# Empty tile steps at every seventh step, and two buffers between the two products of the experts

**Profiler page.** How to read it: one execution, slowest core, us unless ns; L and a number is a source line. 1 busy time by engine, 2 the same in 40 slices (tenths; PEclk the granted TensorE clock), 3 DMA queues, 4 the chain that set the end, 5 groups by cost and what they waited for, 6 DMA issues and landing times.

```text
span 1158.3 us, 22010 instructions
## 1 busy us (share of the span) xinstructions
PE 1114.6 (96%) x6635; PEld 931.1 (80%) x6636; DVE 586.6 (51%) x708; ACT 383.0 (33%) x533; POOL 411.5 (36%) x396
## 2 busy tenths in 40 slices
PE   7996989999999999999999999599999999999998
PEld 6885968888888888888888887588888888888887
DVE  5887866465664755746456474543522314141120
ACT  4776144344342433424434343211111112121111
POOL 5440166446362551643746365322110203010000
PEclk9998899999999999999999999799999999999999
DMA  9889468668577685775768878321111102110001
GB/s 339 280 278 381 137 160 206 170 164 204 157 204 175 155 219 120 195 199 138 191 163 207 179 180 203 93 73 54 55 55 37 55 37 55 55 37 24 13 10 64
DMA packets 217205, 165.72 MB, mean 143 GB/s; under 512 B 178528, under 2 KB 180192, under 8 KB 217120
## 3 DMA queue, kind: packets, MB, share of 16 engines
q1 hardware_dynamic: 191776, 89.45, 29.5%
q0 software_dynamic: 17744, 61.61, 19.7%
q10 hardware_dynamic: 7632, 13.90, 3.3%
HBM read 95.19 MB, written 28.31 MB: 107 GB/s over the span
## 4 chain that ended last, share of the span: by engine, by line
PE 90%; DMA 5%; DVE 2%; issue 1%; ACT 1%; SPq 1%; POOL 0%; DVEq 0%; POOLq 0%; ACTq 0%
PE A_ps L1307 9%; PE A_ps L1309 9%; PE A_ps L1308 9%; PE H_ps L1307 8%; PE H_ps L1309 8%; PE H_ps L1308 8%; PE Y_ps L1307 8%; PE Y_ps L1308 8%; PE Y_ps L1309 8%; DMA hTp<-hp 3%; PE O_ps L1229 2%; PE S_ps L1204 2%; PE X_ps L1309 1%; PE X_ps L1308 1%; PE C_ps L1309 1%; PE C_ps L1308 1%
## 5 line engine op out<-in xcount | busy, mean ns | idle before, releaser
L514 POOL TENSOR_TENSOR wL<-raw,wH 128x1024 f32 (+1 forms) x65 | 168.9, 2598 | 113.9 <-ACT wH L742 105.6
L1307 PE MATMUL A_ps<-x2TH,wH 128*128 128x512 f32 (+1 forms) x456 | 175.5, 385 | 2.9 <-DVE x2TL L1115 2.9
L1049 DVE COPY hc<-hTp 128x2048 uint16<-128x2048 uint16 x55 | 109.0, 1982 | 130.8 <-DMA hTp<-hp 130.8
L1307 PE MATMUL Y_ps<-wH,hTH 128*128 x424 | 166.2, 392 | 7.3 <-issue 5.6
L1308 PE MATMUL A_ps<-x2TL,wH 128*128 128x512 f32 (+1 forms) x456 | 173.2, 380 | 0.0
L1309 PE MATMUL A_ps<-x2TH,wL 128*128 128x512 f32 (+1 forms) x456 | 173.2, 380 | 0.0
L1307 PE MATMUL H_ps<-wH,xTH 128*128 (+1 forms) x424 | 166.5, 393 | 3.7 <-DVE xTL L1037 3.6
L1309 PE MATMUL H_ps<-wH,xTL 128*128 (+1 forms) x424 | 165.7, 391 | 0.0
L1308 PE MATMUL Y_ps<-wL,hTH 128*128 x424 | 165.7, 391 | 0.0
L1309 PE MATMUL Y_ps<-wH,hTL 128*128 x424 | 165.7, 391 | 0.0
L1308 PE MATMUL H_ps<-wL,xTH 128*128 (+1 forms) x424 | 165.6, 391 | 0.0
(11 more groups left out here) (216 smaller groups left out, 1610.6 us busy)
## 6 DMA issues: line engine op xcount, KB each, us to landing
raw<-weights POOLq DMA_DIRECT2D x66, 512.0 KB, 4.5
y_rows<-ys ACTq DMA_DIRECT2D x53, 256.0 KB, 2.4
vS<-vW SPq DMA_DIRECT2D x24, 520.0 KB, 4.3
qs<-qT SPq DMA_DIRECT2D x24, 256.0 KB, 5.3
out<-raw SPq DMA_DIRECT2D x24, 256.0 KB, 2.0
kB<-kW SPq DMA_DIRECT2D x12, 446.0 KB, 5.8
x_rows<-x_front SPq DMA_DIRECT2D x16, 256.0 KB, 7.5
raw<-weights SPq DMA_DIRECT2D x6, 512.0 KB, 6.3
```

Source lines behind the costliest of these rows:

```text
L514: pool.tensor_tensor(wL[:, bass.ds(at, CH)], src, wH[:, bass.ds(at, CH)].bitcast(F32), ALU.subtract).then_inc(w_split, 1)
L1049: dve.tensor_copy(hc[:].bitcast(U16).rearrange("p k (c two) -> p two k c", two=2), hTp[:].rearrange("p (two k) c -> p two k c", two=2)).th ...
L1307: mm(out_, xH, wH_, start=first, stop=False)
```

**Timings so far.**

- median of three runs: 1158.7 us
- profiled execution: 1159.86 us, span 1158.3 us
- PE busy: 1114.6 us (96%)
- DVE, ACT, POOL busy: 586.6, 383.0, 411.5 us
- granted TensorE clock, mean: 0.982
- stores of result tiles (y_rows<-ys): 53
- DMA hTp<-hp on the chain that ended last: 3%

**Computes.**

```python
def reference(**a):
    x = chunked_attention(q, k, v, mem_k, mem_v)      # 4 batches, 8 heads, 768 rows, head width 64
    x = x.transpose(0, 2, 1, 3).reshape(3072, 512)

    logits = x @ w_gate + log1p(exp(x @ w_noise)) * noise     # 8 experts
    top2, top2_w = two_best(logits), softmax_of_two_best(logits)
    out = zeros(3072, 512)
    for e in range(8):
        for k in range(2):
            mask = top2[:, k] == e
            h = maximum(x[mask] @ w1[e], 0)                   # 512 -> 1024
            out[mask] += top2_w[mask, k, None] * (h @ w2[e])  # 1024 -> 512

    h = maximum(maximum(out @ u1, out @ u2), out @ u3)        # 512 -> 768, three times
    return h @ u_out                                          # 768 -> 512
```

**Modification.** The empty steps no longer lie at the end. A step t with t % 7 == 6 can be empty (6, 13, ..., 48); `least(t)` says from how many tiles on it is used, and the late ones become empty first. With 53 tiles the empty steps are 41 and 48, and steps 53 and 54 hold tiles. The tables that map rows, tiles and experts to steps are shifted on VectorE by a few small operations. `hp` and `hTp` get two buffers each. h_join(t+2) moves one step later (it is now h_join(t+1) of the same loop pass, ahead of hT_low), and xTH_copy and xT_low stand ahead of hTH_relu and hT_low. Small operations that count the stores needed by the first gathers move from the end of VectorE's loop to ahead of it. The rows of the first tokens are gathered into other buffers, their first combination moves from GpSimd to VectorE, which first splits one chunk of weights, and the 28 small transposes between X_ps and C_ps are gone. Branches in TensorE's program now stand at every seventh step, and TensorE's loop has three passes of 14 steps.

```diff
-SURE = TOPK * U // 2 * 2
+GAP = 7
+SURE = (TOPK * U - 3) // 2 * 2
...
-        hTp = sb("hTp", [P, 2 * FK, P], U16, sc)
+        hTp = [sb(f"hTp{i}", [P, 2 * FK, P], U16, sc) for i in range(2)]
         hc = sb("hc", [P, FK, P], F32, sc)
-        hp = sb("hp", [P, 2 * F], U16, sc)
...
-        g_more = [sb(f"g_more{i}", [P, D], F32, sc) for i in range(4)]
+        hp = [sb(f"hp{i}", [P, 2 * F], U16, sc) for i in range(2)]
...
             transpose_x(2, 1, 0, third=True)
-            transpose_h(0, True)
-            with sp.Fori(0, (T - 3) // 2) as i:
+            transpose_h(0, 0, True)
+            transpose_x(3, 1, 1)
+            transpose_h(1, 1, True)
+            with sp.Fori(0, (T - 5) // 2) as i:
                 for j in range(2):
-                    transpose_x(2 * i + 3 + j, i + 1, 1 - j)
-                    transpose_h(2 * i + 1 + j)
-            for t in range(T - 2, T):
-                transpose_h(t)
+                    transpose_x(2 * i + 4 + j, i + 1 + j, j)
+                    transpose_h(2 * i + 2 + j, j)
+            transpose_x(T - 1, (T - 3) // 2, 0)
+            for t in range(T - 3, T):
+                transpose_h(t, t % 2)
 
...
-
-            def stored(counts, lowest):
-                for j in range(2):
-                    n = pool.value_load(counts[0:1, j:j + 1], min_val=lowest, max_val=16 * (T // 2 + 1))
-                    pool.wait_ge(y_stored[j], n)
-                    apart()
...
-            pool.tensor_scalar(b, b, wt[:, 1, 0:1], None, ALU.mult).then_inc(ab_weighed, 1)
-            pool.tensor_scalar(a, a, wt[:, 0, 0:1], None, ALU.mult).then_inc(ab_weighed, 1)
-            pool.wait_ge(ab_weighed, 2)
-            pool.tensor_tensor(a, a, b, ALU.add).then_inc(x2_first, 1)
-            gather_first_rows(2)
-            gather_first_rows(3)
             for j in range(2):
                 pool.wait_ge(xT_landed[j], 16 * ((T + 1 - j) // 2))
+                apart()
+            gather_first_rows(2)
+            pool.wait_ge(x_joined, T)
+            gather_first_rows(3)
             pool.wait_ge(xTL_ready, T)
-            stored(nstored_i, 16 * (NE // 2))
+            for j in range(2):
...
             high_first(4)
             high_first(5)
 
-            def first_planes(t, j):
+            def first_planes(t, r, j, first=False):
                 act.wait_ge(l1_half, t + 1)
-                act.wait_ge(hT_landed, 16 * t)
-                act.copy(hp3[:, :, 0:F // 2], H_bits[j][:, :, 0:F // 2]).then_inc(h_first, 1)
...
                 hTH_relu(1 + j, 1 - j)
-                xTH_copy(3 + j, 1 - j)
                 high_due(2 + j)
                 y_out(j, 0, j, True)
 
             with act.Fori(0, (SURE - 2) // 2) as i:
                 for j in range(2):
...
+            to_gap = small[:, 6, 0:1]
+            step(ts(to_gap, small[:, 1, NE - 1:NE], -float(GAP), float((GAP - 1) * (T + 1)), ALU.mult, ALU.add))
             step(tt(R[12][:], inc[:], BACK, ALU.add))
...
+            step(dve.tensor_copy(slot_l[:], slot_f[:]))
+            step(ts(col_i[:], slot_l[:], 7, None, ALU.arith_shift_right))
             KU = TOPK * U
             cflat = "p k u -> p (k u)"
-            dve.tensor_copy(col_b[:], col_i[:].rearrange(cflat))
             step(dve.tensor_copy(col_f[:], col_i[:]))
+            step(ts(shift_i[:, 0], col_f[:].rearrange(cflat), to_gap, 43.0, ALU.add, ALU.mult))
+            step(ts(shift_i[:, 1], shift_i[:, 0], 8, None, ALU.arith_shift_right))
+            stt(out=col_b[:], in0=shift_i[:, 1], scalar=0.0, in1=col_f[:].rearrange(cflat), op0=ALU.max, op1=ALU.add)
             step(stt(out=row_b[:], in0=col_f[:].rearrange(cflat), scalar=-float(P), in1=slot_f[:].rearrange(cflat),
                      op0=ALU.mult, op1=ALU.add))
             dve.wait_ge(const_step, 10)
...
             dve.wait_ge(r_table, 1)
             ts(tokidx[:], G_ps[:, 0:T], float(MID), None, ALU.add).then_inc(r_done, 1)
-            tstart = small[:, 2]
+            step(ts(small[:, 3], tend, -1.0, None, ALU.add))
+            step(ts(small_i[:, 0:2], small[:, 2:4], to_gap, 43.0, ALU.add, ALU.mult))
+            step(ts(ends_i, small_i[:, 0:2], 8, None, ALU.arith_shift_right))
+            step(stt(out=small[:, 4:6], in0=ends_i, scalar=0.0, in1=small[:, 2:4], op0=ALU.max, op1=ALU.add))
+            step(ts(small[:, 7], small[:, 5], 1.0, None, ALU.add))
+            tstart, tend = small[:, 4], small[:, 7]
 
             def all_tiles(row):
                 return row.unsqueeze(1).to_broadcast([P, T, NE])
...
                 dve.wait_ge(xTH_ready, t + 1)
                 dve.tensor_tensor(xTL[j][:], xc[:], xTH[j][:].bitcast(F32), ALU.subtract).then_inc(xTL_ready, 1)
 
-            def second_planes(t, j, first=False):
+            def second_planes(t, r, j, first=False):
                 dve.wait_ge(l1_done, t + 1)
                 if not first:
-                    dve.wait_ge(hT_landed, 16 * t)
-                dve.tensor_copy(hp3[:, :, F // 2:F], H_bits[j][:, :, F // 2:F]).then_inc(h_second, 1)
...
-            def h_join(t, first=False):
-                dve.wait_ge(hT_landed, 16 * (t + 1))
+                    dve.wait_ge(hT_landed[j], 16 * r)
+                dve.tensor_copy(hp3[j][:, :, F // 2:F], H_bits[j][:, :, F // 2:F]).then_inc(h_second, 1)
+
...
             xT_low(2, 0)
-            h_join(0, True)
-            second_planes(1, 1)
+            second_planes(1, 0, 1, True)
+            h_join(0, 0, 0, True)
             hT_low(0, 0)
             x_join(3, 1, 1)
-            h_join(1)
...
-            with dve.Fori(0, (T - 5) // 2) as i:
-                for j in range(2):
-                    t = 2 * i + j
-                    second_planes(t + 2, j)
-                    hT_low(t + 1, 1 - j)
-                    xT_low(t + 3, 1 - j)
-                    x_join(t + 4, i + 2, j)
-                    h_join(t + 2)
-            for r, (count, to) in enumerate(((small[:, 5, 0:1], nfirst_i), (ntiles_i[:], nstored_i))):
-                for j in range(2):
-                    pair = pairs_i[:, 2 * r + j]
-                    step(ts(pair[:, 0:1], count, float(1 - j), None, ALU.add))
-                    step(ts(pair[:, 1:2], pair[:, 0:1], 1, None, ALU.arith_shift_right))
-                    ts(to[:, j:j + 1], pair[:, 1:2], 4, None, ALU.logical_shift_left).then_inc(r_stores, 1)
+            step(tt(small[:, 3], small[:, 3], small[:, 2], ALU.add))
+            step(dve.tensor_reduce(small[:, 5, 0:1], small[:, 3], axis=AX.X, op=ALU.max))
+
+            step(ts(small[:, 5, 1:2], small[:, 5, 0:1], to_gap, -1.0, ALU.add, ALU.add))
+            step(ts(small_i[:, 0, 0:1], small[:, 5, 1:2], 43.0, None, ALU.mult))
+            step(ts(small_i[:, 1, 0:1], small_i[:, 0, 0:1], 8, None, ALU.arith_shift_right))
+            step(stt(out=small[:, 5, 2:3], in0=small_i[:, 1, 0:1], scalar=0.0, in1=small[:, 5, 0:1], op0=ALU.max,
+                     op1=ALU.add))
+            step(tt(pairs_i[:, 0], small[:, 5, 2:3].to_broadcast([P, 2]), seg[:, 0, 0:2], ALU.add))
+            step(ts(pairs_i[:, 1], pairs_i[:, 0], 1, None, ALU.arith_shift_right))
...
+            ts(nfirst_i[:], pairs_i[:, 1], 4, None, ALU.logical_shift_left).then_inc(r_stores, 1)
             dve.wait_ge(r_a2, 1)
             step(ts(m_s[:, 6], m_s[:, 5], 1.0, 1e-9, ALU.add, ALU.add))
             step(dve.reciprocal(wt[:, 0], m_s[:, 6]))
             tt(wt[:, 1], wt[:, 0], m_s[:, 5], ALU.mult).then_inc(wt_ready, 1)
+            with dve.Fori(0, (T - 5) // 2) as i:
+                for j in range(2):
+                    t = 2 * i + j
+                    second_planes(t + 2, i + 1, j)
+                    xT_low(t + 3, 1 - j)
+                    h_join(t + 1, i + j, 1 - j)
+                    x_join(t + 4, i + 2, j)
+                    hT_low(t + 1, 1 - j)
             for t in range(T - 5, T - 1):
                 if t + 2 < T:
-                    second_planes(t + 2, t % 2)
...
             def combine_first(u):
                 combine(u, (g_landed + g_first)[u], 32, ga_first[u], gb_first[u])
 
+            dve.wait_ge(l1_done, T)
+            split_rest(POOL_CH, POOL_CH + 1)
+            combine_first(0)
             combine_first(1)
             x2T_low(0, 0, 0, True)
             x2T_low(0, 1, 0, True)
             combine_first(2)
-            dve.wait_ge(l1_done, T)
-            split_rest(POOL_CH, POOL_CH + 1)
             combine_first(3)
             x2T_low(0, 2, 0, True)
...
                 last.then_inc(tiles_done, 1)
 
-            def up_if_any(t, j):
-
-                with pe.If(ntiles > t):
+            def may_miss(t):
+                return t % GAP == GAP - 1
+
+            def least(t):
+                return T - 1 - (T - GAP - t) // GAP
+
+            def up_if_any(t, j, more=None):
+                with pe.If(ntiles > more):
                     up(t, j)
                 with pe.Else():
                     tr(W_ps[:, 0, 0:P], ident[:], ident[:]).then_inc(l1_half, 1)
```

(169 more changed lines are left out.)

7 lines of the change are left out of this document (removed).

**Predicted.** The prediction took TensorE as full in mid expert stage, so only the end pays: about 19.5 us removed less 7.5 added leaves 12 to 13, giving 1146 us, between 1138 and 1153.

**Effect.** Slower: a run takes 2.0% more time than it did.

The changed kernel takes 1184.43 us (median of four, 1181.07 to 1186.8), the kernel before beside it 1159.12 us (1155.57 to 1161.65). The ratio is 1.0202, with a 95% interval of 1.0165 to 1.0239. Forecast were 1146 us, and the range of 1138 to 1153 does not hold the time. Nearly all of the difference in the traces arises before the last stage: A_ps starts at 771.00 us instead of 748.36, 22.6 us later, and the span is 23.1 us longer. Medians and ranges in this text leave out slow executions, of which there was one in each of the last two experiments (1191.0 and 2744.03 us).

What follows compares the result with a forecast made beforehand.

Steps and rivals of the forecast that it cites:

- picture of the middle of the stage: Mid expert stage: TensorE busy 100 of 100 us, so nothing that merely relieves another engine can pay there.
- 5 us of waits at the two empty steps: Moved empty steps: TensorE waits at an empty down and an empty up, 5 us added for both steps.
- 5.4 us of waiting for the last real tile: End of expert stage: TensorE's gap before the low part of the last real tile is removed, 5.4 us.
- 2.4 of slow product: End of expert stage: the last real tile's product takes 5.4 us instead of 7.8, 2.4 removed.
- about 10 of the way to the next stage: Between the expert stage's products and A_ps: about 10 of 13.75 us removed.
- 1.5 of its slow start: Start of A_ps, the next stage: slow start removed, 1.5 us.
- up to 2.6 for a run of three down products: End of stage: last tile's chain about 13.4 us against 10.8 of products, up to 2.6 added, say 1.5.
- the 3.5 estimated: Between the products and A_ps: transpose, copy and subtraction remain, estimated at 3.5 us.
- the operations themselves, 0.7 us: Empty up: the down product needs its low part 5.4 us earlier, adding perhaps 0.7 us.
- 3.6 us instead of 2: Empty down: next up follows directly while VectorE does planes (1.22), then xTL (0.68); some 2 us of wait.
- about 1 us of cost, in part given back: Start of stage: new small steps ahead of the first product cost about 1 us, second buffer gives part back.
- strongest way to a slower kernel: Other engines and weight stream cannot make up 10.8 us per empty step, longer start adds: 1161 us; slower's chance 0.03.

Runs made afterwards that it cites:

- the last two experiments: Changed kernel with short loop and old order of joins, 1169.54 us; the same with the empty steps also back at 53 and 54, 1175.49 us.

**Why the prediction was wrong.**

**The main cause of the slower time was not in the sum at all: the jump back of TensorE's longer loop.** The change put branches at every seventh step of TensorE's program and with them made a loop of three passes of 14 steps out of one of 2 steps. At each return TensorE stood still (4.98 and 4.28 us, with no wait that the profile shows), and the product after it began at half the full clock (granted clock 0.50 for its first 4 us) and took 8.17 and 8.06 us instead of 5.44: 14.9 us in all. With the loop made short again, which also takes out its branches, the kernel took 1169.84 us instead of 1184.43. With the loop written out and all the branches kept it took 1171.26 us. In the kernel before, the longer loop alone, without branches, raised the time by a ratio of 1.0122 (1.0081 to 1.0164). The step of the prediction that failed is its picture of the middle of the stage: it took TensorE to stay full there except for 5 us of waits at the two empty steps, and gave the new loop, whose three passes of 14 steps stand in the description of the change, no term and no reason for leaving it out.

**The end of the stage was read rightly in the main.** The forecast was that 5.4 us of waiting for the last real tile, 2.4 of slow product, about 10 of the way to the next stage and 1.5 of its slow start would go, less up to 2.6 for a run of three down products. Measured were 15.7 us gained up to the start of A_ps and 2.2 us of waits among the last three products. The way to A_ps took 5.9 us instead of the 3.5 estimated, as TensorE waited 2.65 us for the second combination, whose rows were gathered late. The 1.5 us of slow start in A_ps did not go: its first 36 matmuls took 6.26 us at a granted clock of 0.66, before 5.80 us at 0.72, and from there to the end of the span it is 410.4 us, before 409.9.

**The price of an empty step in the middle was mis-sized by a factor of three.** The forecast was 5 us for both; the trace shows 16.8. At the first empty up (where TensorE skips an up product), the down product that should have followed at once came only 4.5 us later, when its low part was ready: the join of that tile stood in VectorE's order behind xT_low of the next step, which waited for ScalarE's copy, which stood behind two copies of weights (the second waited 2.4 us for its DMA), the copy of a result and ScalarE's half of the planes. The estimate took only the operations themselves, 0.7 us, and no queue ahead of them. The first empty down cost 3.6 us instead of 2, as xTL took 2.13 us there instead of 0.68; at the second empty step the two gaps were 1.4 and 2.4 us. And after the longest gap and the last one a product ran slow, 8.36 and 7.20 us instead of 5.44; this was counted at the end of the stage but not here.

**A term was missing: the order of the joins.** With h_join one step later, ScalarE waits for it in nearly every step (176 us in all between 175 and 700 us, 17 before), and xTL comes late again and again: 8.4 us, most of it in small waits. That ScalarE's wait is what makes xTL late is argued from the order of its queue; the move of h_join and the move of the copies ahead of it were not tried apart. With the old order put back and the empty steps last, TensorE was busy for all 415 of 415 us between 175 and 590 us, against 410.55 with the new order. Yet the time did not fall: 1175.49 us (1170.44 to 1181.48) against 1167.93 (1167.5 to 1169.82), and why it rose is only in part known. Part of it is the start of the stage, where the new order gains.

**The start of the stage was forecast with the wrong sign.** The forecast was about 1 us of cost, in part given back. The stage's first product does start 0.6 us later, but its sixth starts 4.0 us earlier than before (170.6 against 174.6 us). From the first to the sixth are 28.9 to 31.8 us in the traces of the four kernels with the new order of the joins, 33.5 us before, and 34.0 and 35.4 us in the two that have the two buffers but the old order. So by these traces, one of each kernel, the gain comes with the order of the joins and not with the second buffers.

**The way to the other side was named in part.** The prediction's strongest way to a slower kernel, at 1161 us, was that the other engines and the weight stream cannot follow the jump at an empty step, and that the start gets longer. TensorE did lose 16.8 us around the empty steps, but that alone would have about cancelled the 15.7 us gained at the end, and the start got shorter. With the short loop the ratio to the kernel before is 1.0109 (1.0077 to 1.0141), and with the short loop and the empty steps put back at the end it is 1.0087 (1.006 to 1.0115), so moving them brought nothing. The 1184 us needed the loop as well.

**What to carry to other kernels.**

Before a branch at every n-th step is paid for with a longer loop body, compare the rows of the instruction queue: a body that is fetched anew at each pass stalls its engine at each return, and an engine that is full pays for the gap and for the slow clock after it. Here a short loop with straight code after it saved about half of the damage, but it has no branches at the steps below 36 and so is right only for inputs with 53 tiles or more; straight code throughout saved as much and keeps every branch. An empty step in the middle is only free if every in-order engine has its results for the next product ready early, so look at what stands ahead of them in its queue, and not only at how long they take.

**What was not expected of the hardware.**

Two packets of instructions pass in the 8 us around each of the two stalls of the changed kernel (333 to 341 and 494 to 502 us); elsewhere in the loop one comes about every 19 us. After each of the three gaps of 4.1 to 5.0 us in the changed kernel's expert stage, the granted clock averaged 0.64 to 0.67 over the next product of 24 matmuls, which took 8.1 to 8.4 us instead of 5.44; for the first 4 us it was at the lower of its two levels (0.50, that is 1.2 instead of 2.4 GHz). Of two shorter gaps, the one of 2.10 us at 705.88 was followed by a product of 7.20 us, the one of 3.35 us at 633.77 by none that was slow. So a gap of 5 us cost nearly 8 here, and a shorter one may cost more than itself.
